# Two weight matrices split into high and low parts by transfers instead of by engines, in the ramp of a fused attention and two-layer kernel

### Which function is being tuned?

```python
def _attn_ref(q, k, v):
    ...
    scores = np.where(mask, scale * np.matmul(q, k.transpose(0, 1, 3, 2)), -1000000000.0)
    ...
    return np.matmul(attn, v).astype(np.float32)

def _moe_ref(x, w_in, conv_w, w_out):
    ...
    h = np.maximum(x @ w_in, 0.0)
    ...
    for k in range(K):
        conv_out += conv_w[k][None, None, :] * hp[:, k:k + S, :]
    gate = 1.0 / (1.0 + np.exp(-conv_out))
    return (h * gate @ w_out).astype(np.float32)

def _moe2_ref(x, w_in, w_spatial, b_spatial, w_out):
    h = np.maximum(x @ w_in, 0.0)
    ...
    v_s = np.einsum('ts,bsd->btd', w_spatial, v_n) + b_spatial[None, :, None]
    return ((u * v_s) @ w_out).astype(np.float32)
```

### Which lines change?

The raw buffers of both weights go. GpSimd issues a converting load of each half of w_in straight into the high part's float32r tile; it writes the negated high part into the low tile, and a second transfer of the same half of w_in, with accumulation by addition, turns that into the low part. w_out is loaded whole by one converting transfer; VectorE negates its first five tiles and ScalarE the last three, and two accumulating transfers finish them. TensorE waits for those transfers. The order of TensorE (values ahead of scores in double window 4), of ScalarE, VectorE and GpSimd in the ramp changes around that.

```diff
--- before.py
+++ after.py
@@ -128,11 +128,7 @@
         def v_win(g):
             return v_early[:, g, :] if g < V_EARLY else v_ring[:, (g - V_EARLY) % 3, :]
 
-        raw_in = carve(x2keep, 0, KT, F)
-        OUT_A = 5
-        OUT_EARLY = 3
-        raw_out_a = carve(x2keep, WI, OUT_A, D)
-        raw_out_b = carve(x2keep, 0, FT - OUT_A, D)
+        OUT_EARLY = 5
         x2last = carve(vp, 3 * D, KT, LAST_PART)
         raw_in2 = carve(qk, 0, KT, F)
         raw_sp = carve(vp, 0, ST, S)
@@ -183,17 +179,17 @@
         qk_third = [sem(f"qk_third{i}") for i in range(3)]
         v_loaded = [sem(f"v_loaded{i}") for i in range(3)]
         v_first = [sem(f"v_first{i}") for i in range(2)]
-        in_loaded = [sem(f"in_loaded{i}") for i in range(2)]
-        out_loaded = [sem(f"out_loaded{i}") for i in range(2)]
+        in_hi_loaded = [sem(f"in_hi_loaded{i}") for i in range(2)]
+        in_lo_added = [sem(f"in_lo_added{i}") for i in range(2)]
+        out_hi_loaded = sem("out_hi_loaded")
+        out_lo_added = [sem(f"out_lo_added{i}") for i in range(2)]
         taps_loaded = sem("taps_loaded")
         in2_loaded = sem("in2_loaded")
         sp_loaded = sem("sp_loaded")
         out2_loaded = sem("out2_loaded")
-        split_hi_in = sem("split_hi_in")
-        split_hi_out = sem("split_hi_out")
-        early_hi_out = sem("early_hi_out")
-        split_lo_in = sem("split_lo_in")
-        split_lo_out = sem("split_lo_out")
+        in_negated = sem("in_negated")
+        out_negated_early = sem("out_negated_early")
+        out_negated_late = sem("out_negated_late")
         in2_hi = sem("in2_hi")
         in2_lo = sem("in2_lo")
         late_hi = sem("late_hi")
@@ -308,9 +304,12 @@
         N_PIECES = WI // 512
         SPLIT_V = [*range(KT, 2 * KT), *range(KT)]
 
-        def raw_out(t):
-
-            return raw_out_a[:, t, :] if t < OUT_A else raw_out_b[:, t - OUT_A, :]
+        w_in_t = w_in.rearrange("(t p) n -> p t n", p=P)
+        w_out_t = w_out.rearrange("(t p) n -> p t n", p=P)
+
+        def negated(t):
+
+            return wout[1][:, t, :], wout[0][:, t, :].bitcast(F32)
 
         def in_piece(t, i):
 
@@ -361,16 +360,12 @@
                 sp.dma_start(qk[:, QK * first:QK * end], qk_steps[b, :, QK * first:QK * end]).then_inc(loaded, 16)
 
 
-            w_in_t = w_in.rearrange("(t p) n -> p t n", p=P)
-            w_out_t = w_out.rearrange("(t p) n -> p t n", p=P)
             load_steps(0, 0, 2, qk_first)
             load_steps(0, 2, 4, qk_second)
             load_steps(0, 4, 6, qk_rest)
             load_steps(0, 6, NB, qk_last)
-            sp.dma_start(raw_in[:, :, 0:F // 2], w_in_t[:, :, 0:F // 2]).then_inc(in_loaded[0], 16)
             for g in range(V_EARLY):
                 load_v(g)
-            sp.dma_start(raw_in[:, :, F // 2:F], w_in_t[:, :, F // 2:F]).then_inc(in_loaded[1], 16)
             load_v(4)
             sp.dma_start(taps[:, :], conv_w).then_inc(taps_loaded, 16)
             sp.wait_ge(score_done, 2)
@@ -393,11 +388,6 @@
                 if n == 0:
                     load_v(5)
                     load_v(6)
-                    sp.dma_start(raw_out_a, w_out_t[:, 0:OUT_A, :]).then_inc(out_loaded[0], 16)
-                if n == RAMP - 1:
-
-                    sp.wait_ge(split_lo_in, N_PIECES)
-                    sp.dma_start(raw_out_b, w_out_t[:, OUT_A:FT, :]).then_inc(out_loaded[1], 16)
 
             sp.wait_ge(score_done, DOUBLES)
             sp.dma_start(raw_in2, w_in2.rearrange("(t p) n -> p t n", p=P)).then_inc(in2_loaded, 16)
@@ -529,7 +519,7 @@
                     n = FT * c + f
                     if c == 0 and f % KT == 0:
 
-                        pe.wait_ge(split_lo_in, N_PIECES // 2 if f == 0 else N_PIECES)
+                        pe.wait_ge(in_lo_added[f // KT], 16)
                     if f >= 3:
 
                         pe.wait_ge(relu_done, n - 2)
@@ -550,7 +540,7 @@
                 if d == 0:
                     if c == 0:
 
-                        pe.wait_ge(split_lo_out, t + 1)
+                        pe.wait_ge(out_lo_added[t // OUT_EARLY], 16)
 
                     pe.wait_ge(gated_lo, FT * c + t + 1)
                 if t == 0:
@@ -578,8 +568,8 @@
             transposes(1)
             values(1)
             transposes(2)
+            values(2)
             scores(4)
-            values(2)
             for c in range(NC - 1):
                 up(c)
                 done = 0
@@ -720,15 +710,11 @@
                     last = nc.scalar.activation(xt[0][:, :, dst], x_acc(n)[:, :, src], ACT.Copy)
                 last.then_inc(x_hi, 1)
 
-            def split_in(i):
-
-                act.wait_ge(in_loaded[i // KT], 16)
-                nc.scalar.activation(in_piece(win[0], i), in_piece(raw_in, i), ACT.Copy).then_inc(split_hi_in, 1)
-
-            def split_out(t):
-
-                act.wait_ge(out_loaded[0 if t < OUT_A else 1], 16)
-                nc.scalar.activation(wout[0][:, t, :], raw_out(t), ACT.Copy).then_inc(split_hi_out, 1)
+            def negate_out(t):
+
+                act.wait_ge(out_hi_loaded, 16)
+                low, high = negated(t)
+                nc.scalar.activation(low, high, ACT.Copy, scale=-1.0).then_inc(out_negated_late, 1)
 
             def gate_high(c, f):
                 W = WIDTH[c]
@@ -770,22 +756,16 @@
 
                             act.wait_ge(x2_filled, KT * c)
                         gate_high(c, f - 2)
-                    if c == 0 and f in (3, 5, 7):
-                        split_out(OUT_EARLY + (f - 3) // 2)
+                    if c == 0 and 2 <= f < 5:
+                        negate_out(OUT_EARLY + f - 2)
 
             exponentials(0)
             exponentials(1)
             exponentials(2)
-            split_in(0)
-            split_in(1)
             x_high(0)
             exponentials(3)
-            split_in(2)
             x_high(1)
-            split_in(3)
             x_high(2)
-            for i in range(4, 8):
-                split_in(i)
             exponentials(4)
 
             act.wait_ge(taps_loaded, 16)
@@ -798,9 +778,6 @@
                         exponentials(n + 2)
                     if n == CYCLES[c][0]:
                         gate_high(c, FT - 1)
-                    if n == RAMP:
-                        for t in range(FT - 2, FT):
-                            split_out(t)
             up(NC - 1)
             gate_high(NC - 1, FT - 1)
 
@@ -938,19 +915,11 @@
                 vec.tensor_copy(prob_t[:, :, :].rearrange("p (c i) n -> p c (i n)", c=2), pt_ps[:, :, :]
                                 ).then_inc(prob_t_done, 1)
 
-            def out_low(t):
-
-                if t < OUT_EARLY:
-                    dve.wait_ge(early_hi_out, t + 1)
-                else:
-                    dve.wait_ge(split_hi_out, t - OUT_EARLY + 1)
-                vec.tensor_tensor(wout[1][:, t, :], raw_out(t), wout[0][:, t, :].bitcast(F32), ALU.subtract
-                                  ).then_inc(split_lo_out, 1)
-
-            def out_high(t):
-
-                dve.wait_ge(out_loaded[0], 16)
-                vec.tensor_scalar(wout[0][:, t, :], raw_out(t), 1.0, None, ALU.mult).then_inc(early_hi_out, 1)
+            def negate_out(t):
+
+                dve.wait_ge(out_hi_loaded, 16)
+                low, high = negated(t)
+                vec.tensor_scalar(low, high, -1.0, None, ALU.mult).then_inc(out_negated_early, 1)
 
             def gate_low(c, f):
                 W = WIDTH[c]
@@ -987,8 +956,6 @@
                         vec.tensor_tensor(y, h_pad[:, n % 3, 1:W + 1], y, ALU.mult).then_inc(gated_done, 1)
                     if f >= 2:
                         gate_low(c, f - 2)
-                    if c == 0 and f in (5, 7):
-                        out_low(OUT_EARLY + (f - 5) // 2)
 
             def keep_x2(c, d):
 
@@ -1013,20 +980,19 @@
             vec.tensor_tensor(prob[:, 0, :, :], prob[:, 0, :, :],
                               recip[:, 0, :].unsqueeze(2).to_broadcast([P, HEADS, P]), ALU.mult
                               ).then_inc(prob_first, 1)
-            softmax_maximum(3)
             reciprocals(1)
             copy_transposed(0)
+            softmax_maximum(3)
             reciprocals(2)
             copy_transposed(1)
             x_low(0)
+            copy_transposed(2)
             reciprocals(3)
-            copy_transposed(2)
             x_low(1)
+            x_low(2)
             softmax_maximum(4)
-            x_low(2)
             for t in range(OUT_EARLY):
-                out_high(t)
-                out_low(t)
+                negate_out(t)
             copy_transposed(3)
             reciprocals(4)
 
@@ -1045,15 +1011,10 @@
                     if ending:
                         keep_x2(c, 1)
                         keep_x2(c, 2)
-                    if n == RAMP:
-                        out_low(FT - 3)
                     if n + 2 < DOUBLES:
                         reciprocals(n + 2)
                     if i == 0:
```

(54 more changed lines are left out.)

### Where does the old version spend its time?

One profiled execution on the slowest core, in us unless ns is written; L12 is line 12 of the kernel. 1 busy time (PEld: TensorE's weight loads), 2 busy tenths in 40 slices (PEclk: granted clock), 3 DMA queues, 4 the chain that ended last, 5 costly groups with the idle time before them and its releaser, 6 DMA issues.

```text
span 497.4 us, 9322 instructions
## 1 busy us (share of the span) xinstructions
PE 474.9 (95%) x3776; PEld 430.6 (87%) x3776; DVE 275.3 (55%) x484; ACT 249.0 (50%) x654; POOL 87.7 (18%) x147
## 2 busy tenths in 40 slices
PE   4689789999999999999999999999999999999997
PEld 4589788887888888888899989989998999989996
DVE  4799965895739854695369454833063503450130
ACT  4878753984548652884088384154213521261212
POOL 2772213223124213132021110010000100010000
PEclk9989999999999999999999999999999999999999
DMA  8950153013400321012200600001000110002002
GB/s 323 391 198 2 52 203 109 0 43 107 150 2 0 107 86 43 1 40 102 93 3 1 205 0 1 1 0 72 25 0 3 47 49 1 0 1 96 1 0 97
DMA packets 13439, 33.03 MB, mean 66 GB/s; under 512 B 1362, under 2 KB 1362, under 8 KB 13396
## 3 DMA queue, kind: packets, MB, share of 16 engines
q1 hardware_dynamic: 13396, 32.43, 18.3%
HBM read 27.71 MB, written 4.72 MB: 65 GB/s over the span
## 4 chain that ended last, share of the span: by engine, by line
PE 81%; DVE 8%; ACT 7%; issue 1%; DMA 1%; POOL 1%; POOLq 0%; ACTq 0%; DVEq 0%
PE dense L439 43%; PE pt_ps L439 9%; PE score L439 9%; PE pt_ps L656 6%; PE score L656 6%; ACT vp L709 3%; PE dense L516 3%; PE pt_ps L491 2%; PE score L474 2%; DVE tmp L977 2%; DVE wr L947 1%; DVE negmax L910 1%; DMA qk<-qk_steps 1%; POOL ident L1304 1%; DVE qk L1109 1%
## 5 line engine op out<-in xcount | busy, mean ns | idle before, releaser
L439 PE MATMUL dense<-xr,wr 128*128 128x512 f32 (+2 forms) x480 | 102.7, 374 | 2.4 <-DVE xr L929 2.4
L439 PEld LDWEIGHTS dense<-xr,wr 128*128 128x128 f32 x480 | 88.6, 190 | 15.1 <-DVE xr L929 2.5
L439 PE MATMUL dense<-ar,wr 128*128 128x512 f32 (+2 forms) x456 | 99.3, 374 | 0.0
L439 PEld LDWEIGHTS dense<-ar,wr 128*128 128x128 f32 x456 | 82.3, 188 | 11.0
L977 DVE SCALAR_TENSOR_TENSOR tmp<-tmp,taps 128x512 f32<-128x512 f32 (+2 forms) x80 | 57.3, 717 | 22.2 <-ACT tmp L759 20.7
L439 PE MATMUL dense<-wr,xr 128*128 128x512 f32 x216 | 49.7, 390 | 0.0
L709 ACT ACTIVATE vp<-score,bias 128x128 f32<-128x128 f32 x128 | 45.1, 393 | 8.9 <-DVE bias L914 8.8
L1232 POOL TENSOR_TENSOR vp<-vp,recip 128x1024 f32<-128x1024 f32 x16 | 31.0, 1938 | 96.6 <-DVE recip L923 96.6
L439 PEld LDWEIGHTS dense<-wr,xr 128*128 128x128 f32 x216 | 40.4, 188 | 8.2
L751 ACT ACTIVATE tmp<-dense 128x512 f32<-128x512 f32 (+2 forms) x40 | 22.0, 549 | 34.6 <-PE dense L439 34.6
L1304 POOL TENSOR_TENSOR ident<-ident,minus_half 128x1 f32<-128x1 f32 x18 | 9.9, 550 | 151.6 <-DVE ident L1099 151.6
(11 more groups left out here) (111 smaller groups left out, 693.0 us busy)
## 6 DMA issues: line engine op xcount, KB each, us to landing
vp<-v_rows SPq DMA_DIRECT2D x32, 256.0 KB, 4.1
qk<-qk_steps SPq DMA_DIRECT2D x10, 768.0 KB, 5.0
out_t<-vp SPq DMA_DIRECT2D x16, 288.0 KB, 2.1
x2keep<-w_in SPq DMA_DIRECT2D x2, 1024.0 KB, 11.0
qk<-w_in SPq DMA_DIRECT2D x1, 2048.0 KB, 7.9
qk<-qk_steps SPq DMA_DIRECT2D x3, 512.0 KB, 4.8
x2keep<-w_out SPq DMA_DIRECT2D x1, 1280.0 KB, 14.5
vp<-w_spatial_t SPq DMA_DIRECT2D x1, 1152.0 KB
```

The costliest lines, as they stand in the source:

```text
L439: last = mm(dst, stationary(a, t), moving(c, t), start=(t == 0 and n == 0), stop=(t == of - 1 and n == 2))
```

### How fast was the old version?

| | |
|---|---|
| median of 3 runs | 501.23 us (499.93 to 501.26) |
| the profiled execution's own time | 499.25 us |
| its span | 497.4 us |
| TensorE matmul busy | 474.9 us (95%) |
| VectorE busy | 275.3 us (55%) |
| ScalarE busy | 249.0 us (50%) |
| GpSimd busy | 87.7 us (18%) |
| moved by transfers | 33.03 MB |
| granted TensorE clock, mean | 0.997 |
| w_in raw, 2 loads of 1024 KB | 11.0 us from issue to landing |
| w_out raw, first load, 1280 KB | 14.5 us from issue to landing |

### Did it help?

Slower: a run takes 1.5% more time than it did.

The changed kernel takes 508.06 us (median of 4 runs, 505.71 to 508.98), the kernel before 500.58 us beside it. The ratio is 1.0147 with a 95% interval of 1.0122 to 1.0172: slower by 7.5 us. The span of the profiled execution grew from 497.4 to 505.5 us. TensorE is busy 478.5 us instead of 474.9, VectorE 265.2 instead of 275.3, ScalarE 243.9 instead of 249.0, GpSimd 95.7 instead of 87.7, and 37.21 MB are moved instead of 33.03.

A forecast was written before the change was run, and what follows sets the result against it. TensorE was taken to bound the kernel once its first up-projection runs, so only the ramp could pay: 501.2 - 4.0 (waits) + 0.7 (later start) = 497.9 us, range 494.5 to 503.0.

The forecast's parts named there:

- the term for the start: Ramp: the first up-projection's start at 27.16 us moves by -1 to +2 us, in the mean +0.7.
- this danger: Ramp, GpSimd: its negations stand ahead of its first normalisation, at 15.04 us in a chain that x needs; no size given.
- the end of that chain: Ramp: w_in's first half, with load, four GpSimd negations and accumulating transfer of 1 MB more, put at 25 to 29 us.
- A negation is cheaper than the subtraction: Ramp: one negation per piece stays, claimed cheaper than VectorE's 1.65 us subtraction at 28.04.
- The rival that was named: Ramp: accumulation at half rate lands w_in's halves 5 to 8 us later; about 504 us; slower by over 0.3%: 0.23.
- The gain of 4.0 us: Ramp: two TensorE waits go, 3.8 us, and further waits of about half a microsecond shrink; about 4 us in all.
- both waits: TensorE's waits for the exponentials, 2.53 us at 59.51 and 1.29 us at 67.75, expected to go: 3.8 us.
- The later wait: TensorE's wait of 1.29 us at 67.75 for the exponentials, expected to go.
- The earlier one: TensorE's wait of 2.53 us at 59.51 for the exponentials, expected to go.
- The prediction's reason for the earlier wait: Exponentials are late because VectorE, which feeds their maxima, is busy with w_out's halves, as in 2.94 us at 60.33.
- After the ramp: Behind the ramp TensorE is full, so a gain in the ramp reaches the end; no size of its own.

### Why was the prediction wrong?

The prediction said 497.9 us (494.5 to 503.0), from 501.2 less 4.0 us of gain plus 0.7 us for a later start of the first up-projection. Measured were 508.06 us beside 500.58.

**The step that failed is the term for the start, +0.7 us; it measured +11.35 us (27.16 to 38.51).** The main cause of the loss is w_in's part of the change, and in it GpSimd: its first four negations, 5.87 us, and its wait for the load that they need, to 16.48 us, were put ahead of attention's normalisations. The first of those moved from 15.04 to 23.51 us, and TensorE waited 8.14 us for it. With w_in's part alone the kernel took 509.59 us, 8.7 us more than the kernel before beside it; with w_out's part alone it took 500.50, the time of the kernel before. With w_in's part alone but its negations on VectorE and GpSimd's normalisations in front it took 504.08, so 5.5 us went with the negations on GpSimd. The prediction named this danger and gave it no price. It could have been counted from the trace before: a load that takes 11.0 us and is issued at about 5 us, and four operations on GpSimd that took 5.06 us as subtractions, ahead of a normalisation that stood at 15.04 us on the path.

**Nor was the order on GpSimd the whole matter.** With the normalisations put first, the kernel took 511.12 us: the transpositions were back at 18 us, but the first addition went out at 26.18 and the up-projection waited 9.84 us for it, and w_out's load landed later still. Load, negations and accumulating transfer form one chain: in the changed kernel 11.7 us, 5.9 us with 0.4 us of gaps, and 8.8 us, so it ends 31.5 us after the start of the span, where the up-projection used to start at 27.16. The prediction put the end of that chain at 25 to 29 us. (From these bounds the start would move by -2.2 to +1.8 us; the prediction has -1 to +2.)

**"A negation is cheaper than the subtraction" was wrong where it counted, and rested on a row that says something else.** The 1.65 us of VectorE's subtraction at 28.04 was not its own length: the same instruction took 0.69 us at 33.17, when GpSimd's subtractions beside it had ended at 32.25. On VectorE a negation takes 0.42 us, but w_in's were on GpSimd: 1.47 us each, against 1.27 us for the first four subtractions that they replace. The Trainium skill, page "GPSIMD Engine Reference", section "Performance versus the Vector engine", reckons 1.8 cycles per element at best, 769 ns for 512 elements. The trace shows 1,470 ns for 512 elements with a change to float32r, nearly twice that best case, and the measurement decides.

**The rival that was named, accumulation at half the plain rate, was true and a smaller part.** While w_out's addition had the transfer engines nearly to itself they were full at 181 GB/s, against 391 GB/s in the ramp before; first the changed kernel, then the kernel before:

```profile
46.00:50.00 4.00, 4.00 (x24) 4.00 (x23) 3.87 (x8) 3.57 (x8) 0.58 (x3) 1.00 1.05 181
```

```profile
8.00:24.00 16.00, 10.00 (x237) 8.54 (x230) 12.19 (x23) 14.34 (x70) 8.14 (x6) 1.00 1.05 391
```

With the negations on VectorE, w_in's part alone had a ratio of 1.0059 to the kernel before with accumulating transfers, 1.0017 with plain loads of the same bytes in their place and 0.9983 without them: 2.1 us for accumulating, 1.7 us for reading twice, each to about 1.3 us either way. The first of these kernels took 504.08 us, which is the prediction's price for this rival, but by luck: the prediction's 504 has the gain of 4 us taken off, and this kernel's 504.08 has not.

**The gain of 4.0 us came out, in size, as 3.7 us, but more than half of it not by the removal of w_out's work.** From the start of the up-projection to the scores of double window 8 the kernel before needs 46.62 us (27.16 to 73.78), the changed one 42.93 (38.51 to 81.44); the second row of each pair below is that of the scores. The removal of both waits was to give 3.82 us.

```profile
51.03 1.22 DVE L910 TENSOR_REDUCE negmax<-score 128x8 f32<-128x1024 f32 x1
...
73.78 0.41 PE L461 MATMUL score<-mask,ident_b 64*64 64x512 bf16 x4
```

```profile
60.16 1.22 DVE L887 TENSOR_REDUCE negmax<-score 128x8 f32<-128x1024 f32 x1
...
81.44 0.41 PE L451 MATMUL score<-mask,ident_b 64*64 64x512 bf16 x4
```

The later wait, 1.29 us before double window 7, went as forecast, and it goes only with w_out's part: with w_in's part alone it is still 1.28. The earlier one fell only from 2.53 to 1.89 us. The maximum that it follows (the first row of each pair) came 23.87 us after the start of the up-projection before and 21.65 us after the change, 2.2 us sooner. But it came just as soon, 21.64 us after the start, in the kernel with w_in's part negated on VectorE and without additions, where w_out is still split by engines; with w_out's part alone it came at 23.64 us. Where GpSimd subtracts for w_in beside VectorE, VectorE's work for w_out is stretched: its six instructions in the kernel before took 6.8 us, and 3.3 us in the kernel without that company; its five negations took 4.44 us with w_out's part alone and 1.76 us in the changed kernel. Of the 3.5 us between 6.8 and 3.3, 1.3 go to a maximum that w_in's part moves behind the start, and 2.2 are left. These 2.2 us thus came with w_in's part, by taking GpSimd's subtractions away. The prediction's reason for the earlier wait, w_out's subtractions such as the 2.94 us at 60.33, can't hold for it, since that row stands behind the wait, which ends at 59.51.

**What was not counted: the clock.** After TensorE's wait of 8.14 us it came back at 1.2 GHz instead of 2.4 (granted clock 0.50 from 24 to 36 us), and each group of 32 products up to the up-projection took 1.98 us instead of 1.15. With 56 transposes in that wait the clock held and the kernel took 506.05 us, 1.5 to 2.4 us less. In the kernel before, the up-projection's first tile and the transpositions behind it also ran at half clock, 3.39 instead of 2.36 us for the tile; that cost nothing, for with the clock held there, the scores of double window 6 stood at 59.60 us as against 59.51. The Trainium skill, page "TensorE: Matmul & The Clock Gate", section "Part 1: The HAM clock gate", says that the clock has two levels and that the lower one is the default after idling; the trace agrees, 0.50 and 1.00 being the levels seen.

**After the ramp** the prediction held: TensorE is full, and what the ramp lost reached the end nearly whole: 7.66 us at the scores of double window 8, 8.1 us in the span. The sum with measured terms is -3.7 + 11.35 = +7.65 us.

### What carries over to other kernels?

Count an operation moved to another engine by that engine's own rows, and by what then stands behind it in that engine's order; an engine that is busy 18% of the span can be the one on the path in the ramp. Read an operation's length where nothing runs beside it: a subtraction on VectorE that shows 1.65 us beside GpSimd's work takes 0.69 us alone. Splitting by transfers turns one load into load, negation and accumulating transfer in series (26.8 us in the changed kernel, from 4.68 to 31.5 us), so it belongs where that chain has time, not ahead of the first product. An operation that waits for a transfer blocks everything behind it on its engine: w_out's load, queued behind two accumulating transfers, landed 18.4 us after issue, and VectorE stood still for 11 us.

### What was unexpected of the hardware?

- An accumulating transfer to SBUF filled the transfer engines (share 1.05) at 181 GB/s of bytes counted once, where plain ones moved 391.
- VectorE's instructions can take many times their length beside GpSimd's: five negations took 6.16 us with GpSimd's subtractions running and 1.76 us without, one on 128x8 elements 3.52 us instead of 0.17, and the subtraction above 1.65 us instead of 0.69. The Trainium skill, page "SBUF — State Buffer", section "SBUF: two separate sides", calls the port pair that the two share an exclusive lock and not a split of bandwidth; the rows agree in that single negations of the five lasted up to 1.53 us, about as long as one of GpSimd's subtractions beside them (1.40 us). But the 3.52 us span more than one of them, and that a lock is the cause is not shown by any run here.
- Issuing a converting or accumulating transfer of 0.75 to 2 MB is itself a row of 0.8 to 1.6 us on GpSimd.
